# Gram products of the next unit issued directly behind the off-diagonal and apply products

**Trace summary.** One profiled execution on the slowest core, in us unless ns is written; L12 is line 12 of the kernel. 1 busy time (PEld: TensorE's weight loads), 2 busy tenths in 40 slices (PEclk: granted clock), 3 DMA queues, 4 the chain that ended last, 5 costly groups with the idle time before them and its releaser, 6 DMA issues.

```text
span 910.8 us, 30083 instructions
## 1 busy us (share of the span) xinstructions
PE 874.5 (96%) x13274; PEld 573.5 (63%) x13274; DVE 572.8 (63%) x1456; ACT 213.3 (23%) x564; POOL 113.9 (13%) x151
## 2 busy tenths in 40 slices
PE   5989999999999999999999999999999999999993
PEld 4965665566566566656665666566555557776672
DVE  8968757858867886775776576712411336665563
ACT  3121210220131022102110211121011116555552
POOL 3010010011010110011001101000100133332232
PEclk9999999999999999999999999999999999999997
DMA  9940004001400320051006000100390013454411
GB/s 349 361 148 14 29 20 157 9 21 25 151 29 1 124 80 2 1 157 47 2 1 184 19 2 1 54 2 1 74 394 1 18 55 146 177 203 160 173 34 34
DMA packets 21070, 78.78 MB, mean 86 GB/s; under 512 B 3816, under 2 KB 12037, under 8 KB 18032
## 3 DMA queue, kind: packets, MB, share of 16 engines
q1 hardware_dynamic: 11328, 62.06, 19.0%
q10 hardware_dynamic: 6912, 9.55, 2.9%
q0 software_dynamic: 2736, 5.75, 2.1%
HBM read 64.69 MB, written 12.84 MB: 85 GB/s over the span
## 4 chain that ended last, share of the span: by engine, by line
PE 89%; DMA 4%; issue 2%; DVE 2%; POOL 1%; ACT 0%; SPq 0%; POOLq 0%; DVEq 0%; ACTq 0%
PE ps L1203 21%; PE ps L1192 21%; PE ps L1216 20%; PE ps L1268 6%; PE ps L1260 6%; PE ps L1042 3%; PE ps L1105 2%; DMA out<-sig,idx_s 2%; PE ps L1158 2%; PE ps L1119 2%; PE ps L1134 1%; DMA prod<-in_turned_moe_w_out 1%; PE ps L1087 1%; PE ps L1075 1%; PE ps L1147 1%
## 5 line engine op out<-in xcount | busy, mean ns | idle before, releaser
L1192 PE MATMUL ps<-xT,shared 128*128 128x384 f32 x576 | 204.2, 490 | 0.7 <-ACT xT L958 0.7
L1203 PE MATMUL ps<-xT,shared 128*128 128x384 f32 x576 | 204.5, 491 | 0.0
L1216 PE MATMUL ps<-wo,prod 128*128 128x393 f32 x576 | 198.2, 497 | 0.0
L764 DVE TENSOR_TENSOR prod<-sig,ps 128x384 f32<-128x384 f32 x96 | 53.2, 554 | 163.8 <-PE ps L1203 163.0
L1216 PEld LDWEIGHTS ps<-wo,prod 128*128 128x128 f32 x576 | 107.2, 189 | 75.8 <-issue 0.6
L1192 PEld LDWEIGHTS ps<-xT,shared 128*128 128x128 f32 x576 | 107.3, 190 | 72.4 <-issue 0.8
L1203 PEld LDWEIGHTS ps<-xT,shared 128*128 128x128 f32 x576 | 107.0, 190 | 70.2
L963 ACT ACTIVATE sig<-ps 128x384 f32<-128x384 f32 x96 | 47.2, 491 | 279.7 <-PE ps L1192 279.7
L700 DVE TENSOR_TENSOR arena<-arena 128x30 f32<-128x30 f32 (+14 forms) x240 | 79.7, 332 | 8.2
L698 DVE TENSOR_TENSOR arena<-arena 128x30 f32<-128x30 f32 (+14 forms) x240 | 79.3, 330 | 6.3
L1268 PE MATMUL ps<-arena,tt 128*32 128x96 f32 x3328 | 79.1, 246 | 3.6 <-ACT yb L1016 3.4
(11 more groups left out here) (180 smaller groups left out, 681.4 us busy)
## 6 DMA issues: line engine op xcount, KB each, us to landing
arena<-in_moe_w SPq DMA_DIRECT2D x16, 1536.0 KB, 11.1
arena<-in_kq SPq DMA_DIRECT2D x7, 1536.0 KB, 10.3
x_scratch<-x ACTq DMA_DIRECT2D x24, 196.5 KB, 3.7
arena<-in_kn SPq DMA_DIRECT2D x8, 576.0 KB, 4.2
shared<-in_v SPq DMA_DIRECT2D x8, 576.0 KB, 10.6
arena<-in_kr SPq DMA_DIRECT2D x8, 576.0 KB, 5.9
out<-x ACTq DMA_DIRECT2D x24, 192.0 KB, 4.9
prod<-in_turned_moe_w_out SPq DMA_DIRECT2D x1, 2304.0 KB, 12.7
```

The costliest lines, as they stand in the source:

```text
L764: nc.vector.tensor_tensor(prod[:, f, :], sig[:, f % 2, :], ps_m[3 - f % 2][:, 0:CT], ALU.mult)\
L1192: last = nc.tensor.matmul(ps_m[f % 2][:, 0:CT], wg[:, a, f * P:(f + 1) * P], xT[:, a, :], start=(a == 0), stop=(a == KT - 1))
L1203: last = nc.tensor.matmul(ps_m[3 - f % 2][:, 0:CT], wv[:, a, f * P:(f + 1) * P], xT[:, a, :], start=(a == 0), stop=(a == KT - 1))
L1216: last = nc.tensor.matmul(ps_m[t][:, 0:XW], prod[:, a, t * P:(t + 1) * P], wo[:, a, :], start=(a == 0), stop=(a == NF - 1))
```

**Starting point.**

- median of 3 runs: 911.35 us
- profiled execution: 912.53 us
- its span: 910.8 us
- TensorE matmuls busy: 874.5 us (96%), 13274
- TensorE weight loads busy: 573.5 us (63%)
- VectorE busy: 572.8 us (63%)
- ScalarE busy: 213.3 us (23%)
- mean granted TensorE clock: 0.995
- dense gate and value products (L1192, L1203): 204.2 and 204.5 us
- dense output products (L1216): 198.2 us
- Gram products (L1042): 31.6 us, 1536 matmuls

**Reference program.**

```python
def _attn_ref(q, k, v, beta):            # q, k, v: (4, 8, 768, 48)
    k_n = k / (norm(k) + 1e-06)
    state = zeros((B, H, D, D))
    for t in range(S):
        y[:, :, t] = q[:, :, t] @ state
        v_old = state^T k_n[:, :, t]
        state = state + beta_t * outer(k_n[:, :, t], v[:, :, t] - v_old)
    return y

def _moe_ref(x, w_gate, w_val, w_out):   # x: (3072, 384), 384 -> 1536 -> 384
    return (sigmoid(x @ w_gate) * (x @ w_val)) @ w_out

# _moe2_ref: rows with x @ w_skip > 0 get x + p * (relu(x @ w1[e]) @ w2[e])
# for their best of 8 experts e; the others pass unchanged
```

**Change tried.** The next unit's Gram thirds 0 and 1 are issued directly after the off-diagonal products 0 and 1, and third 2 directly after the first step's apply products. Their masks ("pt"), the squares of the norm, and the start of the next unit's preparation move along. The number of dense pieces between the stages changes with them. From unit 2 on, the thirds take banks 2 and 3, 0 and 1, 2 and 3, where they took 0 and 1, 2 and 3, 0 and 1, and the waits that guard the banks are changed to match.

```diff
             order.append(("off", q, 0))
-            dense(1.2)
+            if follows:
+                order += [("gram", q + 1, 0), ("pt", q + 1, 0)]
+            dense(2.0)
             order.append(("off", q, 1))
+            if follows:
+                order += [("gram", q + 1, 1), ("pt", q + 1, 1), ("norm", q + 1, 0)]
             dense(1.1)
+            steps = scan(q)
             if follows:
-                order += [("norm", q + 1, 0), ("gram", q + 1, 0), ("gram", q + 1, 1), ("pt", q + 1, 0)]
-                dense(1.0)
-                order += [("gram", q + 1, 2), ("pt", q + 1, 1), ("pt", q + 1, 2)]
-                dense(0.7)
+                order.append(steps.pop(0))
+                dense(2.0)
+                order += [steps.pop(0), ("gram", q + 1, 2), ("pt", q + 1, 2)]
                 later = prepare(q + 1)
-            steps = scan(q)
+                dense(1.5)
...
-        first = 4 if (q, i) == (0, 2) else 2 * (i % 2)
+        first = 4 if (q, i) == (0, 2) else 2 * ((i + (q >= 2)) % 2)
...
             if q:
-                pe.wait_ge(pt_ready, min(3 * q + 6, 3 * Q))
+                pe.wait_ge(pt_ready, min(3 * q + 5, 3 * Q))
...
-                if q >= 2 and i < 2:
-                    pe.wait_ge((y1_ready, tt_ready)[i], q)
-                elif q >= 2:
-                    pe.wait_ge(pt_ready, 3 * q + 1)
+                if q >= 2:
+
+                    pe.wait_ge((y_copied, y1_ready, q_copied)[i], (GR * (q - 1), q, GR * (q - 1))[i])
...
                 if q:
                     pe.wait_ge(y_copied, GR * q)
+                    pe.wait_ge(pt_ready, min(3 * q + 4, 3 * Q))
...
                     pe.wait_ge(q_copied, reads(s))
+                if unit and i == 0:
+                    pe.wait_ge(pt_ready, min(3 * unit + 6, 3 * Q))
```

**Estimate beforehand.** TensorE's own work was taken as the bound where the change acts. Twelve bursts fewer at 0.19 to 0.40 us each save 2.3 to 4.8 us; taking 3.3 gives 908.0 us, range 905.8 to 910.6.

**After the run.** About level: a run takes 0.45% more time than it did.

The changed kernel takes 915.83 us (median of 8 runs, 914.68 to 919.48), the kernel before 911.63 us (median of 8, 910.54 to 912.74). The ratio is 1.0045, with a 95% interval of 1.0033 to 1.0057: slower by 4.2 us, where 908.0 was forecast. The profiled execution is the slowest of the eight (919.48 us), 3.65 us above the median; its trace shows what happens in a bad run of this kernel, and how much of it the median run has was not traced.

A forecast was written before the change was run, and what follows sets the result against it.

The forecast's parts named there:

- twelve bursts of small products: Units 2 to 7: Gram thirds join off-diagonal products and first apply, two bursts fewer in each of six units.
- 2.3 to 4.8 us: Saving over twelve bursts: 4.8 us if joining saves 0.40 us each, 2.3 if only 0.19; 3.3 taken.
- the first one: Between one unit's diagonal solves and first scan step: TensorE itself bounds, so only its own work time can go down.
- A busy share of 14.90 of 14.90 us with 413 matmuls: Diagonal solves to first scan step: TensorE busy throughout at full granted clock, read as the kernel's bound there.
- 0.19 to 0.40 was taken: Saving per burst: 0.19 us cost to dense neighbours alone, or 0.40 us with the burst's fixed part.
- the fixed part of a burst: Start cost of a small-product burst beyond its products: 0.21 us, from 128 products in 2.07 us and 64 in 1.14.
- The slide of the preparation: Preparation starts about one dense piece later, first solves and scans slide, but ride behind dense work needed anyway.
- The way to the other side that was named: VectorE's queue delays the second third's mask, read waits about 1 us in six units: about 915 us; slower given 0.06.

The follow-up runs named there:

- a second pair: Changed kernel with already met waits between dense products, edges clear of the joint bursts: 933.56 us; with 80 instructions fewer ahead of unit 2, edges inside: 936.86 us.

**Why the prediction was wrong.**

**What was forecast:** TensorE works without a gap where the change acts, so leaving out twelve bursts of small products, each with its switch to and from dense products, shortens its own work by 2.3 to 4.8 us, 908.0 us. **What came:** 915.83 us, slower by 4.2 than the kernel before (911.63).

**The main cause** is that TensorE ran out of instructions. Its program arrives in stretches of 256 instructions, seen from the idle times that stand at the same place modulo 256 in the count of its instructions, in both kernels. The change joins 96 off-diagonal and 64 Gram products (matmul records, with a weight load each) without dense work in between, 320 instructions in 2.7 us. A stretch of 256 that lies whole in such a burst is through in 2.0 us. The packet with the next stretch mostly starts 0.5 to 0.8 us after a stretch has begun, and in none of the eight traces does a stretch begin sooner than 2.2 us after its packet started, so about 1 us is missing. TensorE then stood still for 0.65 to 2.06 us, in the profiled run 4.99 us in four places, against 0.86 us in one place before. The number that shows it: two kernels with the change, in the same order (five dense pieces moved forward in both), of which one has 18 more instructions of waits that are already met at the start, took 922.11 and 931.55 us, though dense work began only 0.3 us later in the second; its trace has four idle times at such edges, 4.4 us, against one of 1.27 us. In a second pair with the same order, the one with the edges in the joint bursts was 3.3 us slower though it had 80 instructions fewer, which cost 29 ns each. The step that failed is the first one, "no wait can be shortened there, and only the time that TensorE spends on its own work can go down": it did not ask whether a wait could be added by the rate at which TensorE goes through its program. A busy share of 14.90 of 14.90 us with 413 matmuls doesn't show how close that limit was.

The Trainium skill, Runtime: NRT & Kernel Launch, section on instruction fetch mechanics, says that the instruction memory is refilled in blocks of 16 KiB, 256 instructions, and calls the cost of crossing a block mostly hidden. The trace agrees with the block (79 packets of 16.3 KB, idle times 256 apart). It was hidden at most of the edges here too, but not behind 2.0 us of small products, nor where the packet started late.

**What made the longest idle times** is that the packet started late, not the burst alone. The 1.55 us came behind a stretch that held a dense piece and lasted 4.1 us: its packet started only 3.56 us into it, behind an idle time of 0.65 us at the edge before. The 2.06 us, and 2.40 and 1.27 us in the two kernels that differ by 18 instructions, came where the packet started 1.6 to 2.3 us into the stretch, within 0.4 us of the end of a 576 KB load of the next unit's keys. That the load holds the packet up is read from these three places and was not tested by moving the load.

**The clock made it dearer.** Behind the idle times of 1.55 and 2.06 us the granted clock fell to its lower level for 3.4 us (0.54 on average over the dense piece), a dense piece took 3.6 to 3.7 us instead of 2.0, and 3.4 us were lost in all. Behind 0.65, 0.73 and 0.86 us it did not fall. The length of the idle time alone doesn't decide it: behind 2.40 us in one run it stayed up, and behind 1.10 us, in the same run, it fell.

**The saving was real, and was sized too high.** Taking idle and half clock out of the stretch between the first dense and the first expert product leaves 680.0 us before and 678.5 after; the kernel before and the changed one, each with 122 instructions of waits at the start, give 679.8 and 678.3, and with 140 the changed one 679.4. Twelve bursts fewer save about 1.5 us, 0.13 us each, where 0.19 to 0.40 was taken, and the 1.5 is good to about 1 us. The term that was mis-sized is the fixed part of a burst, 0.21 us, which was to be saved as well. Behind off-diagonal products a Gram third takes 1.14 us (431.93 to 433.07 in the changed kernel), as much as it took behind dense work. And two thirds that made one burst of 128 before, in 2.07 us, are now apart, which costs 0.21 us a unit; the forecast didn't count that. Only the third behind the apply products is cheaper, by 0.15 us (2.07 us for both, from 527.83 to 529.90, where they took 1.14 and 1.08 apart).

**The slide of the preparation was called harmless, and cost 1.0 us** in the profiled run: an off-diagonal product waited 0.58 us for the turned inverse and a dense piece 0.43 us for the turned rows, both on VectorE, where the kernel before waited for neither. It is the smallest of the three costs.

**The way to the other side that was named** was a read that waits for a late mask, about 915 us. That the time fits is luck, for the reason is another: in the shown unit the second third's mask is done at 348.44 and the read starts at 349.14, and no read waits for a mask.

**The sum for the profiled run:** 4.1 us more issue idle (4.99 against 0.86), 3.4 half clock, 1.0 for VectorE, less 1.5 saved, make 7.0 us, against 687.94 - 680.94 = 7.0 measured. It closes because the 1.5 is what was left over. That run is 3.65 us above the median. How the other seven split is not traced; they lie 3 to 7 us above the median of before, and scatter more: 914.68 to 919.48, where before it was 910.54 to 912.74. That this scatter is from when packets come is likely and not shown.

Left open: what delays a packet where no load runs beside it (350.31 us), what orders some packets ahead of the stretch before theirs, and what the 1.9 us are by which the expert layers of the two kernels with 18 instructions between them differ.

**What to carry to other kernels.**

When small matmuls follow one another, count TensorE's instructions as well as its time: here 256 of them have to last about 3 us, more where the packet is late. Bursts of up to 128 matmul records with a dense piece of 2 us between them mostly kept the kernel fed (4.0 us and more for each stretch), and joining bursts took that away. An idle time of TensorE inside a run of equal products, marked "issue" and at the same place modulo 256 in its program as others, is this and no semaphore; the start of the last instruction packet, 2.2 to 2.7 us before it ends, confirms it. The same code moved by a few instructions can then be microseconds faster or slower, so a small change anywhere ahead has to be judged by its trace.

**Unexpected of the hardware.**

- A wait that is already met is not free on TensorE, even between dense products of 0.33 us: 696 such instructions cost 20.4 us, 29 ns each. In a row, with nothing else to run, 122 of them took up to 12.7 us and 140 up to 14.7, 0.10 to 0.11 us each.
- 18 instructions in the start phase moved the whole kernel by 9.4 us (922.11 to 931.55).
- In three places an instruction packet started within 0.4 us of the end of a 576 KB load, 1.6 to 2.3 us into the stretch before its own, and TensorE stood still for 1.27, 2.06 and 2.40 us.
- The half clock came behind idle times of 1.55 and 2.06 us, and in another kernel behind one of 1.10 us (0.51 granted over 3.5 us) but not behind one of 2.40 us.
